# The gated MLP's last token group in block products of 256 columns, and all output products behind the loop

**Profile.** The page is one execution under the profiler, slowest core; times in us unless marked ns, Lnnn a source line. Parts: engine busy times, 40 slices in busy tenths (PEclk is TensorE's granted clock), DMA queues, the critical chain, the costliest instruction groups (busy, mean ns, idle before and its releaser), DMA issues.

```text
span 520.6 us, 8534 instructions
## 1 busy us (share of the span) xinstructions
PE 512.5 (98%) x3199; PEld 437.8 (84%) x3199; DVE 367.4 (71%) x622; ACT 249.9 (48%) x433; POOL 70.7 (14%) x86
## 2 busy tenths in 40 slices
PE   8999999999999999999999999999999999999995
PEld 8998888888888887887888888778999999999994
DVE  7889998795865647954766675466788687786820
ACT  4754464635353424432424454366565555555511
POOL 5752000000000000010000120044131120301001
PEclk9999999999999999999999999999999999999999
DMA  8996134213130303747344656258999999986011
GB/s 286 381 333 218 51 113 162 102 61 123 40 121 22 102 20 128 226 146 230 102 147 127 232 169 234 92 179 254 318 332 319 294 260 290 275 289 190 1 28 37
DMA packets 37095, 91.58 MB, mean 176 GB/s; under 512 B 7494, under 2 KB 17734, under 8 KB 33470
## 3 DMA queue, kind: packets, MB, share of 16 engines
q1 hardware_dynamic: 28062, 77.61, 44.8%
q0 software_dynamic: 3712, 11.30, 7.3%
q10 hardware_dynamic: 5280, 2.13, 1.7%
HBM read 78.58 MB, written 13.34 MB: 177 GB/s over the span
## 4 chain that ended last, share of the span: by engine, by line
PE 98%; issue 1%; POOL 0%; POOLq 0%; ACT 0%
PE bank L1021 18%; PE bank L946 17%; PE bank L1236 15%; PE bank L1246 13%; PE bank L954 13%; PE bank L978 6%; PE bank L866 2%; PE bank L1150 2%; PE bank L904 2%; PE bank L1169 2%; PE bank L877 2%; PE bank L912 1%; PE bank L1277 1%; PE bank L893 1%; PE bank L1033 1%
## 5 line engine op out<-in xcount | busy, mean ns | idle before, releaser
L1709 DVE TENSOR_TENSOR ewl<-stages,ewh 128x1024 fp32r<-128x1024 f32 x50 | 60.7, 1223 | 12.7 <-ACT ewh L1322 12.7
L1246 PE MATMUL bank<-ewh,eh 128*128 128x512 f32 x192 | 59.5, 391 | 0.0
L1322 ACT ACTIVATE ewh<-stages 128x1024 fp32r<-128x1024 f32 x50 | 52.1, 1051 | 0.1
L1654 ACT ACTIVATE eh<-bank 128x240 fp32r<-128x240 f32 x48 | 17.9, 372 | 52.7 <-PE bank L1236 52.5
L708 POOL DMA_DIRECT2D stages<-expert_w x8 | 4.6, 577 | 256.7 <-DVE more_hl L1709 182.8
L1246 PE MATMUL bank<-ewl,eh 128*128 128x512 f32 x96 | 37.9, 394 | 0.0
L1236 PEld LDWEIGHTS bank<-exh,ewh 128*128 128x128 f32 x224 | 33.1, 188 | 4.2
L1246 PEld LDWEIGHTS bank<-ewh,eh 128*128 128x128 f32 x192 | 32.9, 189 | 4.3
L1236 PE MATMUL bank<-exl,ewh 128*128 128x240 f32 x224 | 34.6, 277 | 0.0
L946 PE MATMUL bank<-xh,gvh 128*128 128x512 f32 x128 | 34.4, 391 | 0.0
L946 PE MATMUL bank<-xl,gvh 128*128 128x512 f32 x128 | 34.2, 389 | 0.0
(11 more groups left out here) (296 smaller groups left out, 1191.8 us busy)
## 6 DMA issues: line engine op xcount, KB each, us to landing
stages<-expert_w SPq DMA_DIRECT2D x21, 1024.0 KB, 8.0
stages<-mlp_w SPq DMA_DIRECT2D x23, 768.0 KB, 4.5
stages<-attn_in SPq DMA_DIRECT2D x18, 512.0 KB, 6.5
stage<-expert_w SPq DMA_DIRECT2D x7, 1024.0 KB, 9.3
stages<-expert_w POOLq DMA_DIRECT2D x8, 512.0 KB, 5.6
stages<-mlp_w SPq DMA_DIRECT2D x13, 256.0 KB, 3.6
stage<-attn_in SPq DMA_DIRECT2D x6, 512.0 KB, 6.9
held<-c SPq DMA_DIRECT2D x12, 256.0 KB, 2.0
```

Source lines behind the costliest of these rows:

```text
L1246: last = mm(bank[:, Y_BANK + t, 0:DM], (ehh, ehl)[z][f % 2][:, t * P:(t + 1) * P], expert_bufs(par)[w][:, f, KD * P:], start=(f == 0 and n ...
L1322: return nc.scalar.activation(dst, src, ACT.Copy)
L1654: nc.scalar.activation(slots(ehh[f % 2]), hidden_psum(f), ACT.Relu).then_inc(ehh_ready, 1)
L1709: V.tensor_tensor(dst, src, high.bitcast(F32), ALU.subtract).then_inc(inc, 1)
```

**Timings so far.**

| what | before |
|---|---|
| median of 3 runs | 522.83 us (522.8 to 524.42) |
| the profiled execution, its own time | 522.95 us |
| span of its trace | 520.6 us |
| PE busy | 512.5 us (98%) |
| DVE busy | 367.4 us (71%) |
| ACT busy | 249.9 us (48%) |
| POOL busy | 70.7 us (14%) |
| granted TensorE clock | 0.998 of full speed |
| PE on the chain that ended last | 98% |

**Computes.**

```python
def _moe_ref(x, w_gate, w_val, w_out):          # x 1536x512, F 1536
    g = x @ w_gate
    silu = g * (1.0 / (1.0 + np.exp(-g)))
    val = x @ w_val
    return (silu * val @ w_out).astype(np.float32)

def _moe2_ref(x, w_gate, w1, w2):               # 8 experts, F 1024
    expert_idx = np.argmax(x @ w_gate, axis=1)
    # gate_w: the softmax share of the chosen expert
    for e in range(E):
        mask = expert_idx == e
        out[mask] = gate_w[mask, None] * (np.maximum(x[mask] @ w1[e], 0.0) @ w2[e])
```

**Patch.** Group 2 joins the block products: `products` appends to each of the seven products the same weight blocks against group 2, which is cut into two halves of 256 columns. The plain start has six units instead of four. All hidden values go to DRAM, and the output products of all three groups run behind the loop as 36 units of `held_out`; their splits run up to four units ahead (`DEEP`), loads come through a ring of six buffers, and the split output weights stay resident. GpSimd makes the sums of weight blocks from pair 2 on, and the differences of group 2's x blocks. The first expert's pieces are split at other places, and the places of routing, of the stores and of the gather are given by units of `held_out`.

```diff
-FIRST_CHUNKS = ((0, 1), (2,), (3, 4), (5,), (6, 7), ())
+HT = GT // 2
+UNITS = ((0, 0), (1, 0), (2, 0), (0, 1), (1, 1), (2, 1))
+PLAIN = len(UNITS)
+RING = 6
+DEEP = 4
+HELD = NG * NF1
+FIRST_CHUNKS = {(1, 9): (0, 1), (1, 10): (2, 3), (1, 11): (4, 5), (2, 10): (6,), (2, 11): (7,)}
...
+            def wait_unit(eng, i):
+
+                g, f = divmod(i, NF1)
+                if f == NF1 - 1:
+                    eng.wait_ge(x2_psum, (g + 1) * KD)
+                else:
+                    eng.wait_ge(held_done, g * (NF1 - 1) + f + 1)
...
@@ POOL
+            for u in range(2, LAST_PAIR + 1):
+                sum_weights(u)
+            pool.wait_ge(mixl_ready, mixed(LAST_PAIR, MIXES - 1))
             for j in range(2):
                 load_chunk(0, j)
...
-            next_chunks(1)
-            next_chunks(2)
+            for q in range(1, PIECES):
+                next_chunks(q)
             gather_a()
-            next_chunks(3)
...
@@ PE
+            def bank_free(g, d):
+
+                if g:
+                    pe.wait_ge((x2f_ready, x2f_odd)[d % 2], (g - 1) * 2 + d // 2 + 1)
...
+            def held_out(g, f):
+                i = g * NF1 + f
+                if g == 0:
+                    pe.wait_ge(held_wol, f + 1)
+                pe.wait_ge(held_hl, i + 1)
                 for d in range(KD):
+                    if f == 0:
+                        bank_free(g, d)
                     for n, (w, x) in enumerate(split_terms):
...
+                    for n in range(2):
+                        where = bank[:, Y_B if i in (S1, S4, A12) else X_B, n * HT:(n + 1) * HT]
+                        at = 0
+                        for w, x in split_terms:
+                            for k in range(KH):
+                                last = mm(where, mix(i, w)[:, n * KH * P + k * P:n * KH * P + (k + 1) * P],
+                                          moving_late[i][x][:, k, :], start=(first and n == 0 and at == 0),
+                                          stop=(at == 3 * KH - 1), skip_group_check=True)
+                                at += 1
+                    last.then_inc(prod_b_ready, 1)
...
+            for v in range(PLAIN):
+                gate_val(v)
             for u in range(1, LAST_PAIR + 1):
                 products(u)
...
+            for f in range(NF1):
+                held_out(0, f)
...
+            for g in range(1, NG):
+                for f in range(NF1):
+                    held_out(g, f)
+                    if f == 0:
+                        logit_product(g - 1)
+                    if f == 1:
+                        turn_logits(g - 1)
+                    if f == 3:
+                        ranks(g - 1)
+                    if g == NG - 1 and f == 6:
+                        table_a()
+                    if g == NG - 1 and f == 8:
+                        transpose_a()
...
@@ ACT
+            def held_unit(i):
+
+                g, f = divmod(i, NF1)
...
+                n = load_of_h(i)
+                act.wait_ge(ring_landed[n % RING], ring_count(n))
+                if i < DEEP:
+                    act.wait_ge(prod_b_ready, late_product(LAST_PAIR, i))
+                else:
+                    wait_unit(act, i - DEEP)
+                copy(h_split(i, 0), ring(n)).then_inc(held_hh, 1)
...
+            for i in range(3, HELD):
+                g, f = divmod(i, NF1)
+                if g and f == 3:
+                    evacuate(g - 1)
+                held_unit(i)
+                if g and f == 8:
+                    store_logits(g - 1)
+                    for b in range(NB):
+                        store_blocks(g - 1, b)
+                for c in FIRST_CHUNKS.get((g, f), ()):
+                    split_first_expert(c)
+            rows_a()
...
@@ DVE
+            for i in range(3, HELD):
+                g, f = divmod(i, NF1)
+                fin = g - 1
+                if g and f == 3:
+                    evacuate(fin)
+                held_unit(i)
...
+                if g == NG - 1 and f == 9:
+                    slots_a()
+                for c in FIRST_CHUNKS.get((g, f), ()):
+                    split_first_expert(c)
+            rows_a()
```

More of the change, by code:

```diff
@@ L79, in _slot_loads @@
     count, at = [ATT_LOADS] * 4, {}
[L81 to L89, removed]
     for f in range(1, NF1):
-        add(("last", f), f % 2)
+        count[f % 4] += 1
+        at[f] = (f % 4, count[f % 4] * 16)
     return at, count
@@ L184, in bass_linear_attention_mlp_moe @@
         c22 = [sb(f"c22_{n}", [P, GT], F32, region1) for n in range(2)]
[L185 to L188, removed]
+        turnh_b = sb("turnh_b", [P, 3, KH, HT], F32R, region1)
+        turnl_b = sb("turnl_b", [P, 3, KH, HT], F32R, region1)
         sums = [sb(f"sums{i}", [P, GT], F32, region1) for i in range(2)]
@@ L304, in bass_linear_attention_mlp_moe @@
         turnl_ready = sem("turnl_ready")
+        turn_b_ready = sem("turn_b_ready")
+        turnh_b_ready = sem("turnh_b_ready")
+        turnl_b_ready = sem("turnl_b_ready")
+        prod_b_ready = sem("prod_b_ready")
+        kept_b_ready = sem("kept_b_ready")
+        c11_b_ready = sem("c11_b_ready")
+        c12_b_ready = sem("c12_b_ready")
+        c22_b_ready = sem("c22_b_ready")
+        sig_b_ready = sem("sig_b_ready")
+        sg_b_ready = sem("sg_b_ready")
+        hid_b_ready = sem("hid_b_ready")
+        own_stored = [sem(f"own_stored{z}") for z in range(2)]
+        late_stored = [sem(f"late_stored{z}") for z in range(2)]
+        ring_landed = [sem(f"ring_landed{i}") for i in range(RING)]
+        x2f_odd = sem("x2f_odd")
         held_stored = [sem(f"held_stored{z}") for z in range(2)]
@@ L423, in turned_x, with turned_late, ring, ring_count @@
             return (turnh, turnl)[low][:, t, :, :]
+        def turned_late(t, low):
+            if t == T4:
+                return (xh, xl)[low][:, 0:KH, 2 * GT + HT:3 * GT]
+            return (turnh_b, turnl_b)[low][:, t, :, :]
         TURN_AT = (0, 3, 1, 2)
+        def ring(n):
+            return stages[:, n % RING * GT:(n % RING + 1) * GT]
+        def ring_count(n):
+            return (n // RING + 1) * 16
+        def load_of_h(i):
+            return 2 * i if i < NF1 else i + NF1
+        def load_of_w(f):
+            return 2 * f + 1
+        def w_high(f):
+            p = HIGH_AT[f]
+            return xh[:, p // 3, p % 3 * GT:(p % 3 + 1) * GT]
+        def w_low(f):
+            p = LOW_AT[f]
+            if p < LOW_IN_X:
+                return xl[:, p // 3, p % 3 * GT:(p % 3 + 1) * GT]
+            return wol_more[:, p - LOW_IN_X, :]
+        def h_split(i, low):
+            return mix(i % DEEP, low)
+        def wait_unit(eng, i):
[4 more added lines that the diff above has]
+                eng.wait_ge(held_done, g * (NF1 - 1) + f + 1)
+        def late(v):
+            return v[:, :].rearrange("p (n c) -> p n c", n=2)
+        H_OF_B = {2: (0, 0), 0: (0, 1), 3: (1, 0), 1: (1, 1)}
+        def h_late(r):
+            z, half = H_OF_B[r]
+            return h_b[z][:, half * HT:(half + 1) * HT]
+        def plain_hidden(v):
+            return (h_own, c12[1], h_b[0], hid, c22[1], h_b[1])[v]
         def by_matrix(v):
@@ L510, in _, with load @@
                 rows_in(n % 4, n)
-            def load(key, f):
-                slot = LOAD_AT[key][0]
-                sp.dma_start(chunk_slot[slot], mlp_w[f]).then_inc(landed[slot], 16)
+            def load(f):
+                slot = LOAD_AT[f][0]
+                sp.dma_start(chunk_slot[slot][:, 0:GV], mlp_w[f][:, 0:GV]).then_inc(landed[slot], 16)
             def pair_chunks(u):
                 for z in range(2):
[L518 to L528, removed]
-                    else:
[L530 to L537, removed]
@@ L539, in _, with store, store_first, store_middle @@
-            sp.wait_ge(o_ready, NT - 3)
-            sp.dma_start(out_rows(0), mlp_w[0][:, GV:MW]).then_inc(landed[0], 16)
+                    load(2 * u + z)
+            def store(g, f, h):
+                sp.dma_start(held[g * NF1 + f], h[:, :]).then_inc((own_stored, held_stored, late_stored)[g][f % 2], 16)
+            def store_first():
+                for v, (g, f) in enumerate(UNITS):
+                    sp.wait_ge(hid_ready, v + 1)
+                    store(g, f, plain_hidden(v))
+            def store_middle(u):
+                for z, r in ((0, R12), (1, R22)):
+                    sp.wait_ge(pair_hid, result(u, r))
+                    store(1, 2 * u + z, (c12, c22)[z][1])
@@ new lines, in store_ends, with ring_free @@
+            def store_ends(u):
+                for z, r in ((0, R11), (1, R21)):
+                    sp.wait_ge(pair_hid, result(u, r))
+                    store(0, 2 * u + z, (h_own, hid)[z])
+                    sp.wait_ge(hid_b_ready, result(u, r))
+                    store(2, 2 * u + z, h_b[z])
+            def ring_free(n):
+                if n >= RING:
+                    at = n - RING
+                    if at >= 2 * NF1:
```

(305 more changed lines are left out.)

370 lines of the change are left out of this document (202 added, 168 removed).

**Forecast.** The prediction took TensorE to bound the kernel wherever the change acts. Its sum was 522.8 - 4.2 (matmuls) + 5 (pieces) + 2 (gather) = 525.6 us, range 518.8 to 529.5.

**After the run.** New time over old: 1.0267, so slower.

The kernel after the change takes 536.63 us (median; before 522.82): slower by a ratio of 1.0267, 95% interval 1.0226 to 1.0308.

What follows compares the result with a forecast made beforehand.

Steps and rivals of the forecast that it cites:

- the gain in matmuls: In PE's block products: 240 matmuls of 512 columns (54.4 us) out, 420 of 256 (50.2 us) in; gain about 4.2 us.
- The stall of the pieces: Behind the loop, before group 2's first unit: round trips of the first expert's pieces make TensorE wait about 5 us.
- The gather's stall: Between `table_a` and `transpose_a`, two units (5.4 us): the stores and then the gather land late, a stall of about 2 us.
- DVE, ACT and GpSimd should keep up: In the block loop, a pair takes about 29 us of PE; the other engines were expected to keep pace.
- The way to the other side: Behind the loop, less traffic shrinks both stalls to about 1 us in all: 519.6 us; faster by over 0.3% got 0.27.

**Why the prediction was right about the side and too small in size.**

The main cause of the measured 13.8 us is two stalls of TensorE behind the loop, 7.0 and 2.6 us of waiting and about 3.9 us of low clock behind them. The change turned 8 us units behind the loop into units of 2.72 us. It put the splits of six of the eight pieces of the first expert's weights, fed through two landing halves, at the last three units of token group 1, right ahead of the copy of group 1's sums out of their banks (the evacuation) that group 2 waits for. And it put the transposes of the rows gathered for the first expert two such units behind the table that the gather needs. With the pieces spread over group 1 and the transposes two units later, and nothing else altered, the kernel took 522.7 us instead of 536.6, the time of the kernel before.

The forecast was 525.6 us. It had both stalls at their right places, and the step that failed is their price: a stall was counted as its waiting alone. Of the 11.0 us by which the forecast fell short, 3.9 are the low clock, which had no term, 2.0 the first stall's length, 0.6 the second's, about 1.7 the gain in matmuls, and 2.1 the start and the end of the loop, which were put at nothing. The rest, under 1 us, was not traced.

Point by point:

- **The stall of the pieces was forecast at about 5 us, and was 7.0 us (1.9 + 5.1).** The mechanism was right: about 20 us for three pairs of pieces was forecast, and from the first piece's copy (281.8) to the last piece's split (302.0) it took 20.2 us. Mis-sized was its start: the forecast let it begin as soon as the unit came free, but ACT was issuing four stores of group 0's rows until 281.2. With these stores issued one unit earlier, and nothing else altered, the pieces began 1.6 us earlier, the landings on the chain were 1.5 us shorter in all, and the waits at the change of group fell to 4.0 us.
- **The gather's stall was forecast at about 2 us and was 2.6 us.** The path held: the stores landed, then the gather, and moving the transposes two units later removed the wait. That the size came near is partly luck. The last store landed in 5.10 us and the gather in 4.74, both less than the 8.8 and 5.7 forecast; against that, ACT issued the four stores one behind the other, the last of them 2.2 us after the first (323.6 against 321.5), which the forecast did not count.
- **What the forecast left out is the clock.** It counted a stall as the time in which TensorE waits. But behind the 5.1 us wait the granted clock of the next 5 us was 0.58 and a unit took 5.10 us instead of 2.75; behind the gather's wait it was 0.55. Together that was about 3.9 us, the largest single term that the sum lacked. The Trainium skill, "TensorE: Matmul & The Clock Gate", section "What's actually happening", has "the default state is throttled, and activity releases the throttle"; this trace agrees as far as it goes, with a granted clock of 1.00 over the 24 us from 308 to 332, in which TensorE was busy throughout, and of 0.58 and 0.55 behind the two waits.
- **The gain in matmuls was forecast at 4.2 us and was 2.5 us.** By its own price the forecast gain is 4.0, as 420 matmuls at 120 ns are 50.4 us and not 50.2. The price of 120 ns for a matmul of 256 columns was right (1.43 us per 12, 119 ns). Not counted were 512-column matmuls that now take 2.75 us per 12 instead of 2.72 (35 such groups, about 1 us), and a hold-up of about 0.3 us at the first 256-column group of the second, third and fourth pair of hidden chunks (1.69 us instead of 1.43). In the third the trace names what TensorE waited for, the last hidden values of the pair before; for the other two it names nothing.
- **"DVE, ACT and GpSimd should keep up" held but for the edges.** No wait for GpSimd's sums is listed. At the end of the loop TensorE waited 1.3 us for DVE's last 256-column hidden values, and the loop began 0.8 us later. The chain just ahead of the loop now goes through ACT's and DVE's splits of x (42.44 to 44.26), where before it was PE throughout.
- **The way to the other side, pieces and rows landing nearly at once, did not come.** The median landing of a piece fell a little (4.8 us against 5.6), but the two on the chain took 6.36 and 5.21, and the wait is landing plus two splits, twice in a row.

Without the stalls the change is worth nothing measurable (522.7 us against 522.8): the 2.5 us of the loop go to the later start, the wait at its end and small costs that were not traced.

**What to carry to other kernels.**

Work that hangs beside a loop (a weight ring, stores, a gather) is placed in units of time, not in units of the loop: when a change makes a unit three times shorter, every such distance has to be gone over again, in microseconds of landing and split. A stall is to be priced with what follows it: here 9.6 us of waiting at two places brought about 3.9 us more at a low clock. But not every wait does: behind one of 2.4 us the clock stayed at 1.00. And an engine's issue of several transfers in a row is work of that engine, to be counted in front of whatever stands behind it.

**What the runs showed of the hardware.**

Four stores of 256 KB issued in a row by ACT took 0.51, 0.55, 1.07 and 1.64 us to issue, so the engine did nothing else for 3.9 us. The four stores of the next group took 3.6 us in the same way.

A wait of 2.6 us was followed by 3.2 us at a granted clock of 0.55, where TensorE had already been slow 30 us before; a wait of 2.4 us at the same place, in the kernel with the pieces spread, was followed by a clock of 1.00. The length of the wait alone does not decide: with the stores one unit earlier, a wait of only 2.2 us was followed by a clock of 0.66 over 3 us. In both cases with a low clock TensorE had stalled some 30 us before, and in the other it had not; whether that decides is open.

Nor did the longer wait cost more in clock. Behind the wait of 5.1 us, 12 matmuls of 512 columns took 5.10 us; behind waits of 4.1 us (transposes two units later) and 4.0 us (stores one unit earlier) they took 5.74. Fed without a stall they take 2.75.

A matmul of 240, 256 and 512 columns took 113, 119 and 227 ns from start to start, each some 13 ns over its columns at 2.4 GHz.
